# Delta-rule attention with 64-row inverse blocks, and an output weight that TensorE turns

### What does this kernel compute?

```python
k_n = k / (norm(k, axis=-1) + 1e-06)              # batch 4, heads 8, seq 768, head_dim 48
for t in range(S):
    y[:, :, t] = einsum('bhd,bhde->bhe', q[:, :, t], state)
    v_old = einsum('bhde,bhd->bhe', state, k_n[:, :, t])
    state = state + beta[:, :, t] * einsum('bhd,bhe->bhde', k_n[:, :, t], v[:, :, t] - v_old)
x = y.transpose(0, 2, 1, 3).reshape(3072, 384)
h = x @ w_in                                       # 384 x 2048
x = maximum(0.01 * h, h) @ w_out                   # 2048 x 384
logits = x @ w_gate; e = argmax(logits, axis=1)    # 8 experts
out = prob(e) * sigmoid(x @ w_output_gate)[e] * (maximum(x @ w1[e], 0) @ w2[e])
```

### What was edited?

The output weight is loaded once, as it lies. TensorE turns its 48 blocks into the transposed form during group 0's inversion, twelve banks that ScalarE copies out, and the product with the router weights moves from the solve of group 0 to ahead of it; the seven matmuls that kept TensorE busy there are gone. GpSimd forms its five sums from the one copy, and ScalarE copies the two plain quarters.

For groups 1 to 5 the inverse of each 64-row block is put together from its two 32-row inverses and a cross block (two steps of small matmuls, `cross`), so the solve has three stages in place of seven. For that VectorE transposes the inverses in two ways (`lay` 0 and 1), ScalarE spreads the blocks of half the partitions and zeroes their other halves (`spread_out`), and GpSimd zeroes the rest (`zero_td`). Group 0 keeps its seven stages. New semaphores and the offsets of some tiles are left out of the diff.

```diff
 STAGES = 2 * NB - 1
+HALF = P // 2
+TURNS = 2
+def solved(g):
+    return 0 if g == 0 else 2 * STAGES + 6 * (g - 1)
+def stored_w(g):
+    return 0 if g == 0 else 2 * NB + 4 * (g - 1)
+def updated_r(g):
+    return 0 if g == 0 else 4 * (NB - 1) + 4 * (g - 1)
+def laid_out(g, n):
+    return 1 if g == 0 else 1 + TURNS * (g - 1) + n
 HB = NF1 // 2
...
     if g + 1 < NG:
-        out.append(("inverse", g + 1, 0))
+        for n_lay in range(TURNS):
+            out.append(("lay", g + 1, n_lay))
+            mlp(2.6)
         out.append(("ks", g + 1, 0))
         mlp(2.6)
-        for s in range(STAGES):
+        out.append(("cross", g + 1, 0))
+        mlp(2.6)
+        out.append(("cross", g + 1, 1))
+        mlp(2.6)
+        for s in range(3):
             out.append(("solve", g + 1, s))
-            mlp(2.6 if s + 1 < STAGES else 2.0)
+            mlp(2.6 if s < 2 else 2.0)
+        if g == 0:
+            mlp(100.0, PAIR_PIECES + NF1)
         if g + 2 < NG:
...
+def half_rows(a, k):
+    lo = (k if a == 0 else 1 - k) * HALF
+    return slice(lo, lo + HALF)
 def block_rows(a, k):
...
-        sizes = dict(mk=U * P, mq=U * P, kt=R * P, qt=R * P, v=U * D, k=U * D, x=BS * BS, g=BS * BS, prod=BS * BS // 4, tdt=U * BS,
+        sizes = dict(mk=U * P, mq=U * P, kt=R * P, qt=R * P, v=U * D, k=U * D, x=BS * BS, prod=BS * BS // 4, tdt=U * BS, g=BS * BS,
                      state=R * P, yt=R * P)
...
         tdt = views["tdt"].rearrange("p (u i) -> p u i", u=U)
+        td_at = sum(sizes[name] for name in list(sizes)[:list(sizes).index("tdt")])
+        td = arena[:, td_at:td_at + U * HALF].rearrange("p (u i) -> p u i", u=U)
+        tn = views["yt"][:, 0:U * BS].rearrange("p (u i) -> p u i", u=U)
+        cross_sb = views["yt"][:, U * BS:U * BS + R * BS].rearrange("p (r i) -> p r i", r=R)
         g_sb = views["g"].rearrange("p (i j) -> p i j", i=BS)
...
         rows = views["rows"].rearrange("p (s x) -> p s x", s=B)
-        woutT = late[:, 0:KD * F1].rearrange("p (k f) -> p k f", k=KD)
+        wout = late[:, 0:NF1 * (DM + NL)].rearrange("p (f n) -> p f n", f=NF1)
+        wout4 = wout.rearrange("p (m c) n -> p m c n", c=2)
         wb = sb("wb", [P, NPR, HB, HALF_N])
+        woutT = wb[:, :, :, :].rearrange("p j m n -> p (j m n)")[:, 0:KD * F1].rearrange("p (k f) -> p k f", k=KD)
         wb_flat = wb[:, :, :, :].rearrange("p j m n -> p (j m n)")
         wroute = sb("wroute", [P, KD, BS])
-        route_t = late[:, KD * F1:KD * F1 + 4 * P]
+        startup = NF1 * (DM + NL)
+        route_t = late[:, startup:startup + 4 * P]
...
             if g >= 1:
-                eng.wait_ge(tdt_ready, g)
+                eng.wait_ge(tdt_ready, laid_out(g - 1, TURNS))
             if g >= TURNED:
...
+        def turn_bank(n):
+            return (hp[:, 0, :], hp[:, 1, :], x2p[:, 0, :], x2p[:, 1, :])[n % 4]
         def score_banks(step):
...
-                part, odd, right = WOUT_PARTS[i // 2]
-                half = slice(i % 2 * HB // 2, (i % 2 + 1) * HB // 2)
-                lo, hi = (HALF_N, DM) if right else (0, HALF_N)
+                f = slice(i * NF1 // WOUT_PIECES, (i + 1) * NF1 // WOUT_PIECES)
                 if i >= 2:
                     wait(wout_loaded[i % 2], 16 * (i // 2))
-                sp.dma_start(wb[:, part, half, 0:hi - lo],
-                             w_out.rearrange("(m c p) n -> c p m n", c=2, p=P)[odd, :, half, lo:hi]).then_inc(wout_loaded[i % 2], 16)
+                sp.dma_start(wout[:, f, 0:DM], w_out.rearrange("(f p) n -> p f n", p=P)[:, f, :]).then_inc(wout_loaded[i % 2], 16)
...
             sp.dma_start(wroute[:, :, 0:NL], w_route.rearrange("(k p) n -> p k n", p=P)).then_inc(route_loaded, 16)
+            load_wout(0)
+            load_wout(1)
             load_rows(v_sb, v_rows, 0, v_loaded)
-            load_halves(woutT, w_out_t, woutT_loaded)
+            load_wout(2)
+            load_wout(3)
             for dst in (kts, qts):
...
             load_halves(win, w_in, win_loaded)
-            for i in range(2 * len(WOUT_PARTS)):
-                load_wout(i)
             move_y(sp, 0, 0, XT_PARTS[:FIRST_MOVES])
...
-                for i in range(2):
-                    pool.wait_ge(wout_loaded[i], 16 * len(WOUT_PARTS))
+                pool.wait_ge(wroute_mm, 1)
                 pool.wait_ge(weights_ready, 1)
-                for i, (res, one, two, op) in enumerate(((5, 3, 0, ALU.add), (0, 0, 2, ALU.subtract), (6, 3, 2, ALU.add),
-                                                         (4, 1, 2, ALU.add), (1, 1, 3, ALU.subtract))):
-                    if i:
-                        pool.wait_ge(mixed, i)
-                    pool.tensor_tensor(wb[:, res, :, :], wb[:, one, :, :], wb[:, two, :, :], op).then_inc(mixed, 1)
+                left, right = slice(0, HALF_N), slice(HALF_N, 2 * HALF_N)
+                b11, b12, b21, b22 = (wout4[:, :, c, n] for c in range(2) for n in (left, right))
+                for part, one, two, op in ((0, b12, b22, ALU.subtract), (1, b21, b11, ALU.subtract), (4, b21, b22, ALU.add),
+                                           (5, b11, b12, ALU.add), (6, b11, b22, ALU.add)):
+                    pool.tensor_tensor(wb[:, part, :, :], one, two, op).then_inc(mixed, 1)
+            def zero_td(g):
+                pool.wait_ge(inv_step, INV * (g + 1))
+                for q in (0, 2):
+                    ins = pool.memset(td[q * BS:(q + 1) * BS, R:U, BS:HALF], 0.0)
+                ins.then_inc(td_zero, 1)
+                pool.wait_ge(td_zero, g)
...
             invert(pool, 1)
+            zero_td(1)
             scale_v(1)
...
                         invert(pool, g + 2)
+                        zero_td(g + 2)
                         scale_v(g + 2)
...
                         invert(pool, g + 2)
+                        zero_td(g + 2)
                 scatter_rows(g)
...
+            def spread_out(g):
+                act.wait_ge(tdt_ready, laid_out(g, 1))
+                for q in (1, 3):
+                    blk = slice(q * BS, (q + 1) * BS)
+                    ins = act.copy(td[blk, :, BS:HALF], td[blk, :, 0:BS])
+                ins.then_inc(spread, 1)
+                act.wait_ge(spread, 2 * g - 1)
+                for q in (1, 3):
+                    blk = slice(q * BS, (q + 1) * BS)
+                    ins = act.copy(td[blk, 0:R, 0:BS], padrows[blk, 0:1].unsqueeze(2).broadcast_to([BS, R, BS]))
+                ins.then_inc(spread, 1)
+            def cross(g, n):
+                act.wait_ge(cross_mm, 2 * g - 1 + n)
+                if n == 0:
+                    act.activation(cross_sb.rearrange("p r i -> p (r i)"), att[:, 0, :], ACT.Copy, scale=-1.0).then_inc(cross_copied, 1)
+                else:
+                    for q in (1, 3):
+                        blk = slice(q * BS, (q + 1) * BS)
+                        ins = act.copy(td[blk, R:U, 0:BS], att[blk, 1, :].rearrange("p (r i) -> p r i", r=R))
+                    ins.then_inc(joined[1], 1)
             def solve(g, s):
...
                     k = s // 2
-                    blk = block_rows(1, k)
+                    blk = block_rows(1, k) if g == 0 else half_rows(1, k)
                     for half in range(2):
-                        act.wait_ge(solve_mm, 2 * STAGES * g + 2 * s + half + 1)
+                        act.wait_ge(solve_mm, solved(g) + 2 * s + half + 1)
                         act.copy(v_sb[blk, 1, half * RH:(half + 1) * RH, :].rearrange("p r d -> p (r d)"),
...
                          score_banks(4 + s)).then_inc(q_copied, 1)
-            act.wait_ge(norm_step, NORM)
-            act.wait_ge(v_loaded, ROW_DMAS)
-            for u in range(U):
-                vu = v_sb[:, u // R, u % R, :]
-                ins = act.activation(vu, vu, ACT.Copy, scale=nrm_rows[:, u:u + 1])
+            for n in range(TURNED_BANKS):
+                j, k = divmod(n, KD)
+                act.wait_ge(wout_turned, n + 1)
+                act.copy(woutT[:, k, j * 4 * P:(j + 1) * 4 * P], turn_bank(n)).then_inc(woutT_copied, 1)
+                if n == 5:
+                    act.wait_ge(norm_step, NORM)
+                    act.wait_ge(v_loaded, ROW_DMAS)
+                if n >= 5 and n % 2:
+                    batch = (n - 5) // 2
+                    for u in range(batch * U // 4, (batch + 1) * U // 4):
+                        vu = v_sb[:, u // R, u % R, :]
+                        ins = act.activation(vu, vu, ACT.Copy, scale=nrm_rows[:, u:u + 1])
             ins.then_inc(v_scaled, 1)
+            act.wait_ge(wroute_mm, 1)
+            act.copy(route_t, hp[:, 0, :]).then_inc(route_copied, 1)
             for s in range(STAGES):
                 solve(0, s)
-                if s == 2:
-                    act.wait_ge(wroute_mm, 1)
-                    act.copy(route_t, hp[:, 0, :]).then_inc(route_copied, 1)
-                if s == 4:
+                if s == 0:
                     act.wait_ge(route_turned, 1)
```

(150 more changed lines are left out.)

### What does the profiler show before the change?

The page is one execution under the profiler, slowest core; times in us unless marked ns, Lnnn a source line. Parts: engine busy times, 40 slices in busy tenths (PEclk is TensorE's granted clock), DMA queues, the critical chain, the costliest instruction groups (busy, mean ns, idle before and its releaser), DMA issues.

```text
span 1090.3 us, 23868 instructions
## 1 busy us (share of the span) xinstructions
PE 1030.6 (95%) x10105; PEld 898.7 (82%) x10105; DVE 479.4 (44%) x1035; ACT 195.2 (18%) x371; POOL 314.1 (29%) x424
## 2 busy tenths in 40 slices
PE   6678998999999999999999999999799999999996
PEld 5457887989989799989998999998578787878784
DVE  6749565375475638383648433645111111111110
ACT  4211111211321233121412111111010101010100
POOL 1319820860078106820484000100321110101010
PEclk8689898999999999999999999999999999999998
DMA  6763210520500241022200054003246231011110
GB/s 133 184 183 70 59 31 2 117 49 13 107 12 1 61 84 35 1 61 37 54 1 31 3 195 182 31 1 131 99 166 227 85 130 37 29 37 37 37 37 11
DMA packets 68056, 76.38 MB, mean 70 GB/s; under 512 B 23183, under 2 KB 55665, under 8 KB 67936
## 3 DMA queue, kind: packets, MB, share of 16 engines
q1 hardware_dynamic: 60592, 51.01, 18.8%
q0 software_dynamic: 6912, 23.89, 6.0%
q10 hardware_dynamic: 464, 0.20, 0.1%
HBM read 58.78 MB, written 12.09 MB: 65 GB/s over the span
## 4 chain that ended last, share of the span: by engine, by line
PE 79%; DVE 11%; POOL 5%; issue 3%; DMA 0%; ACT 0%; SPq 0%; POOLq 0%; DVEq 0%
PE x2p L1113 19%; PE hp L1086 16%; PE x2p L1225 13%; PE hp L1235 13%; PE att L1039 3%; PE att L1030 3%; PE att L973 2%; PE att L1055 2%; PE att L1050 2%; POOL arena L309 2%; POOL arena L305 2%; DVE late L776 2%; DVE arena L309 1%; DVE arena L305 1%; PE hp L1208 1%
## 5 line engine op out<-in xcount | busy, mean ns | idle before, releaser
L1086 PE MATMUL hp<-xt,win 128*128 128x256 f32 x1152 | 262.3, 386 | 2.5 <-DMA xt<-arena 2.5
L1086 PEld LDWEIGHTS hp<-xt,win 128*128 128x128 f32 x1152 | 218.9, 192 | 32.8 <-issue 2.6
L1113 PE MATMUL x2p<-wb,late 128*128 128x200 f32 x1344 | 238.5, 336 | 6.2 <-DVE late L776 6.1
L1113 PEld LDWEIGHTS x2p<-wb,late 128*128 128x128 f32 x1344 | 227.0, 190 | 10.9 <-DVE late L776 8.5
L1225 PEld LDWEIGHTS x2p<-arena 128*128 128x128 f32 x1152 | 132.3, 192 | 6.9 <-ACT arena L662 0.8
L1225 PE MATMUL x2p<-arena 128*128 128x128 f32 x1152 | 132.6, 275 | 0.6 <-ACT arena L662 0.6
L1235 PE MATMUL hp<-arena 128*128 128x384 f32 x384 | 127.8, 486 | 0.0
L582 ACT COPY late<-hp 128x512 f32<-128x512 f32 x96 | 56.2, 585 | 326.0 <-PE hp L1086 326.0
L776 DVE SCALAR_TENSOR_TENSOR late<-late 128x512 f32<-128x512 f32 x96 | 79.5, 828 | 69.4 <-ACT late L582 69.0
L1235 PEld LDWEIGHTS hp<-arena 128*128 128x128 f32 x384 | 71.1, 190 | 44.5
L538 POOL DMA_INDIRECT out<-arena,token x28 | 28.0, 1001 | 262.8 <-DVE arena L942 247.1
(11 more groups left out here) (158 smaller groups left out, 955.3 us busy)
## 6 DMA issues: line engine op xcount, KB each, us to landing
arena<-in_w SPq DMA_DIRECT2D x6, 1536.0 KB, 15.1
arena<-in_w POOLq DMA_DIRECT2D x6, 1536.0 KB, 9.1
arena<-slots SPq DMA_DIRECT2D x29, 201.0 KB, 2.4
arena<-in_qt SPq DMA_DIRECT2D x12, 384.0 KB, 6.0
xt<-arena SPq DMA_DIRECT2D x69, 48.0 KB, 2.0
late<-in_w_out_t SPq DMA_DIRECT2D x6, 512.0 KB, 4.3
win<-in_w_in SPq DMA_DIRECT2D x6, 512.0 KB, 4.1
win<-in_w SPq DMA_DIRECT2D x2, 1536.0 KB, 8.4
```

The source lines that it names most:

```text
L1086: ins = pe.matmul(hp[:, m % 2, j * PAIR_T:(j + 1) * PAIR_T], win[:, k, f * P:(f + 1) * P], xt[:, (2 * g + pair) % 3, k, :], start=(k == 0) ...
L1113: ins = pe.matmul(x2p[:, (NPR * pr + i) % 2, 0:HALF_N], held, wb[:, i, m, :], start=(m == 0), stop=(m == HB - 1))
```

### What were the times without the change?

| quantity | value |
|---|---|
| time, median of 3 | 1090.44 us (1089.63 to 1091.97) |
| the profiled execution's own time, span | 1092.03 us, 1090.3 us |
| TensorE busy | 1030.6 us (95%) |
| VectorE, ScalarE, GpSimd busy | 479.4 us (44%), 195.2 us (18%), 314.1 us (29%) |
| the chain that ended last | PE 79%, DVE 11%, POOL 5%, issue 3% |
| PE idle before the output products (L1113), waiting for the leaky step (DVE L776) | 6.1 us |
| PE idle before the solve's first stage (L1030), waiting for DVE L733 | 4.6 us in 4 waits, the longest 2.1 us |
| ScalarE copy of one 128x512 bank of the first MLP product (L582) | 585 ns, x96 |

### Did it help?

Run time went up by 0.66%.

The changed kernel takes 1098.34 us (median of 8 runs, 1093.22 to 1102.48) where the kernel before, run beside it, took 1090.9 us: a ratio of 1.0066, 95% interval 1.0038 to 1.0095. It is slower by 7.4 us, 0.7%. The forecast was 1060 us.

A forecast was written before the change was run, and what follows sets the result against it. The prediction took TensorE, 95% busy, to bound groups 0 to 4. Terms of -34, -9 and +16 us gave -27 us, or -31 us with faster cross steps: 1060 us forecast, between 1043 and 1076 us.

The forecast's parts named there:

- the shorter solves: TensorE's solves in five groups: 12.1 us each before, 5.2 us after, saving 6.9 us a group, 34 us in all.
- the start: Group 0: router product leaves the solve, GpSimd's sums come earlier, most of the output products' 6.1 us wait goes: -9 us.
- ScalarE's hold: Groups 2 to 4: ScalarE waits for the transpose, copies and zeroes, so TensorE stands 5.5 us each: +16 us.
- faster cross steps: Cross steps of the new solves running below their bound of 1.48 us each: sum -31 us in place of -27 us.
- The clock behind a stand: Groups 2 to 4: "some more" time where the granted clock falls after TensorE stands; no size given.
- The slower side: Spreading holds TensorE 10 us in all five groups at lowered clock, late weight delays group 0 5 us: 1105 us; chance 0.04.

The follow-up runs named there:

- the start's part alone: Kernel before with only the output weight loaded once and turned, router product and sums earlier; seven-stage solves kept: 1080.18 us, ratio 0.9905.

### Why was the prediction wrong?

The main cause of the slower time is the place of one call in ScalarE's order. ScalarE empties the two banks that TensorE fills with the first MLP product. In the solves of groups 1 to 5 it now waits for VectorE's first transpose and then spreads and zeroes inverse blocks for 3.4 us before it copies the next banks; TensorE, with both banks full, stands, 21.6 us in four waits, and runs at half its clock for a while behind them. With that call moved behind the next copy, and nothing else changed, the kernel took 1069.4 us in place of 1098.3 us (1090.6 us before the change). The three parts, each from a run: the start's part alone gains 10.4 us (1080.2 us); the new solve, when it does not hold TensorE, gains 10.8 us more (1069.4 us); the stands and the clock behind them cost 28.9 us. These are successive differences of the medians, so they add up to the measured change, +7.7 us, by construction (+7.4 us against the 1090.9 us of the kernel before that ran beside the changed one).

The prediction forecast 1060 us from three terms, -34 us for the shorter solves, -9 us for the start, +16 us for ScalarE's hold, and a few microseconds for faster cross steps. Two of them failed, the solves by 23 us and the hold, with its clock, by 13 us. Point by point:

- **The solves, -34 us: mis-sized, and the largest error.** A new stage was priced at half an old one, 0.74 us, because the row of an old stage shows 64 records and the new stage has 32 matmuls. But a record is not a matmul here: the trace shows each float32 matmul twice, and the old stage has 32 matmuls too (16 pairs, two heads each). A new stage shows the same 64 records and took 2.07 us against 1.55 us (2.00 against 1.48 us in the count that the prediction used). So TensorE's busy time in the solves of groups 1 to 5 went from 63.6 to 45.7 us: 17.9 us saved and not 34 us. Nor did all of it count: the time fell by 10.8 us from the kernel with the start's part alone. The prediction let the whole saving through, since TensorE bounds these groups; but its wait for VectorE's subtraction ahead of the first new step grew to 9.4 us, from 4.6 us, which is the larger part of the rest.

- **ScalarE's hold, +16 us: right in its mechanism, low in size.** The prediction foresaw that ScalarE's own order would hold TensorE, for 5.5 us in each of three groups; the profile has 7.55, 5.69 and 5.77 us there, and 2.61 us in a fourth solve, 21.6 us in all.

- **The clock behind a stand: named, and left out of the sum.** After the stand of 5.77 us the granted clock was 0.50 for the next 9.8 us, in which TensorE was busy throughout, and 0.67 in the 3.9 us behind them; the product with the state took 6.98 us in place of 3.71 us. Seven useless matmuls in each of three stands brought the kernel from 1098.3 to 1087.6 us, so the clock's share there is 10.8 us, over half of the three stands' own 19.0 us. The page "TensorE: Matmul & The Clock Gate" of the Trainium skill says, in "What's actually happening", that the clock is throttled by default and that activity lifts the throttle; the trace agrees in direction, with its 0.50 behind the stand and its 1.00 where TensorE was kept busy.

- **The start, -9 us: the sum held, its parts did not.** Measured alone it is -10.4 us. The router product, 5.08 us by its row before, did leave the solve of group 0, but the MLP starts only 0.6 us earlier, at 78.6 us. The row before was itself one at the lower clock (0.53; at 1.00, in the kernel with the start's part alone, the product took 2.78 us), and the rest of that solve changed its clock: before, it had 0.63 from 52 to 58 us and 1.00 from 58 to 66 us; after, 0.97 from 52 to 57 us and 0.50 from 57 to 66 us, where its longest stage took 5.51 us in place of 3.19 us. Why the lower clock moved there is open; no run took it apart. The gain came from the sums, as the two traces show: before, the four steps of VectorE's norms with two inputs, 32 elements each, took 3.2 to 3.6 us each while GpSimd's sums ran (78 to 96 us), and the second product then waited 6.1 us for VectorE; after, the sums are over at 69.4 us, the same steps take 0.2 us and the wait is 0.6 us. No run moved the sums alone. The page "SBUF — State Buffer" of the Trainium skill states, in "SBUF: two separate sides", that VectorE and GpSimd share a port pair which one instruction holds for its whole length; the steps of 3.3 us beside sums of 3.6 us (18.20 us for five) agree with that.

- **The slower side.** The prediction's way to a slower end was half right: ScalarE's spreading holds TensorE, at a lowered clock. Its second part, a late weight that delays group 0's solve by 5 us, is in the trace only in small: TensorE waited 5.8 us for the weight to arrive, was done with the router product at 46.1 us, and began the solve at once, 1.4 us later than before (44.6 us). This end was given a chance of 0.04, because the saving that it had to eat up was taken as 34 us.

What stays open is why the matmuls of a new stage follow each other more slowly than those of an old one. The trace before narrows it: an old stage with 64 rows and 32 columns of the array took 1.55 us, as long as one with 32 rows, so the 64 rows alone are not the reason.

```profile
487.33 1.55 PE L1039 MATMUL att<-arena 64*32 64x48 f32 x64
```

### What carries over to other kernels?

Before an in-order engine that empties another engine's buffers is given a new wait, count how long the buffers last, and put the new work behind the next copies that the other engine needs: here the same instructions, one step later, made the kernel 28.9 us faster. A stand of TensorE is to be priced with the stretch behind it, since the lowered clock added over half as much again. And before a stage is priced by a row's count, the program should say how many matmuls that row stands for.

### What did the runs show of the hardware that was not expected?

- Two records stand for one float32 matmul: an old stage has 32 matmuls in the program and 64 records in the trace, and so has a new one.
- A record of a float32 matmul on 64 rows and 64 columns of the array, with 48 columns of data, takes 218 ns, and a row of 64 of them comes to 32 ns a record (2.07 us). On 32 rows and 32 columns it is 201 ns and 24 ns (1.55 us), and the cross steps, whose four blocks use different rows and columns of the array and have 32 columns of data, come to 10 ns a record (1.29 us for 128). A larger block makes the stages fewer, but each takes longer.
- The half clock outlasts the stand, and not by the same time: 5.77 us without a matmul were followed by 9.8 us at 0.50 although TensorE was busy all the while; behind the longer stand of 7.55 us it was back at 1.00 within 5 us.
